# GpSimd's work in pieces of 256 columns and weights prepared a pair ahead, in a kernel of attention and two MLPs

## The chip, the cores and the metric

The kernel runs on one core of a Trainium2 chip. The metric is the time of one execution on the device in microseconds, as the median of several runs. The core has five engines with queues of their own that run side by side and meet only at semaphores: TensorE (PE, with its weight loads as PEld), VectorE (DVE), ScalarE (ACT), GpSimd (POOL) and SyncE (SP), which here issues nearly all transfers.

## The reference, cut to what matters

```python
def _attn_ref(q, k, v):                      # q, k, v: 4 x 8 x 576 x 64
    out_d = sm_attn(q_d, k_d, v_d)           # on means of 4 neighbouring tokens, repeated 4 times
    out_local = ...                          # softmax over |i - j| < 4, times v
    return out_up + out_local

def _moe_ref(x, w_in, w_out, alpha):         # x: 2304 x 512, d_ff 2048
    h = x @ w_in
    g = np.maximum(h, 0.0) + alpha * np.minimum(h, 0.0)
    return g @ w_out

def _moe2_ref(x, w_gate, w_val, w_out, rms_g):   # 2304 x 512, d_ff 1536
    rms = np.sqrt(np.mean(x * x, axis=-1, keepdims=True) + 1e-06)
    xn = x / rms * rms_g
    g = xn @ w_gate
    silu = g * (1.0 / (1.0 + np.exp(-g)))
    return silu * (xn @ w_val) @ w_out
```

The result is `_moe2_ref(_moe_ref(x))`, with x the attention's output as 2304 tokens of 512.

## The kernel before

Every product is in float32 by three matmuls of split operands: each operand is a high part (a copy to `fp32r`) and a low part (operand less high part), and hi*hi, hi*lo and lo*hi are added in PSUM. ScalarE makes the high parts and VectorE or GpSimd the low parts, so each tile that TensorE uses has passed two engines.

**First stage.** The first MLP runs in eight blocks of 288 tokens, while the attention of the next block runs between its matmuls. A block has 16 chunks of 128 hidden units. For chunk c TensorE does `up` (12 matmuls), ScalarE two relus into `pos` and `neg`, VectorE the leaky sum, ScalarE its high part `g1hi`, VectorE its low part `g1lo`, and TensorE does `down` (12 matmuls) two chunks later. `up` of chunk c waits until `neg` of chunk c - 2 is out of its PSUM bank. In the last block there is no attention any more; there the tokens of the first block of the second MLP are prepared (`first_mlp(..., last=True)`; the constants SQ0 to TOPS0_END say behind which chunk each step stands): squares on ScalarE (`norm`), their sums on GpSimd (`square_sums`), a sum over partitions on TensorE, root, inverse, `norm_scale` on VectorE, `token_sums` on GpSimd, and high and low parts of seven token operands (`token_hi`, `token_lo`).

**Second stage.** The second MLP runs in three blocks of 768 tokens. A block has six pairs of hidden chunks (18 pairs in all, n = 0 to 17, p = n % 6). One pair's 2x2 product of tokens and weights is done with seven products instead of eight (a Strassen form: sums of weight parts by `weight_sums`, sums of token parts by `token_sums`). `up2(n, k, m)` is step k of seven for gate (m = 0) or value (m = 1), six matmuls each; `down2(n, t)` is output tile t of six, also six matmuls. TensorE's order in a pair n: steps 0 to 3, output tiles 0 to 2 of pair n - 1, step 4, tiles 3 to 5 of pair n - 1, steps 5 and 6. The last pair does tiles 4 and 5 of pair 16 at its end, and then come the six tiles of pair 17.

Each engine has its own hand-written order for a pair (`pair`, `pair_end`). VectorE: `combine` adds two PSUM results, `product` multiplies silu and value, `g_lo` makes low parts, `y_sum` adds an output tile to `yacc`, `weight_lo` and `out_lo` make low parts of the next pair's gate weights and of the output weights; token and norm steps stand between. TensorE may not start output tile t before `y_sum` of tile t - 2 (two PSUM banks), nor step 0 of a pair before `silu_of(n - 1, 1)` on ScalarE (gate) and `product(n - 1, 2)` (value). GpSimd does `weight_sums(n + 1)` and the value weights' low part (`weight_lo`, one instruction over 1792 columns), and for the next block `square_sums` (p = 0) and `token_sums` (p = 4). SyncE's order for pair n: weights of pair n + 1, tokens of the next block (p = 0), stores of the last block (p = 0), output weights of pair n. The output weights have one buffer, so their load waits until pair n - 1's output tiles are done. The next block's tokens go into `xn`, from which (and from `tf`) the token operands are made, so their load waits for all seven `token_lo` of the block:

```python
            def load_block2(i):
                ...
                    sp.wait_ge(s_x2_out, 16 * NB1 + BEGUN)
                    sp.wait_ge(s_tlo, NS * i)
```

Memory of the first MLP's weights (`W_front`, `W_back`) is used again in the second stage, piece by piece as chunks are done with; waits on `s_h` and `s_g_used` say which.

## Time and profile before

| | us |
|---|---|
| median of 3 runs (1021.1 to 1025.23) | 1021.2 |
| the profiled execution | 1022.47 |
| its span, first to last instruction | 1020.4 |
| TensorE busy (94% of the span) | 963.4 |
| VectorE busy (70%) | 712.3 |
| ScalarE busy (48%) | 491.0 |
| GpSimd busy (33%) | 339.5 |

Times in the trace count from the span's start. The first stage ends and the second begins near 571 us. The rows below come from several views: who waited for whom (total, times, longest), the chain of work that ended last (start, length, what), each engine's instructions in order of time (start, length, engine, line, operation, output and inputs, shapes, count; in brackets the idle time before it and what ended it), busy time in chosen stretches with TensorE's granted clock (1.00 is the full clock), and one line's instructions with their shortest, median and longest duration. Lengths in the chain overlap less than those in the order of time, since matmuls are pipelined.

### The profile page before, as it was taken

Reading aid. Unit: us, or ns where it says so; the run is one execution under the profiler, and the core shown is the slowest. Engines: PE = TensorE matmul, PEld = TensorE weight load, DVE = VectorE, ACT = ScalarE, POOL = GpSimd, SP = SyncE. Lnnn points to the kernel's source line nnn. Section 1 sums busy time; section 2 is a strip of 40 time slices with the busy share of each in tenths; the row PEclk is TensorE's granted clock in tenths of the full one; section 3 lists DMA queues with packets and bytes.
Section 4 is the critical chain, followed back from the end, with each engine's and each line's share of the span. In section 5 each row is a group of like instructions: output and inputs, shape, how many; then the busy total and the mean of one; then the engine's idle time right before and its main releaser. Section 6 shows DMA issues by size and latency. Waiting matters only on the chain.

```text
span 1020.4 us, 19255 instructions
## 1 busy us (share of the span) xinstructions
PE 963.4 (94%) x6991; PEld 914.5 (90%) x6991; DVE 712.3 (70%) x1129; ACT 491.0 (48%) x1023; POOL 339.5 (33%) x287
## 2 busy tenths in 40 slices
PE   8889999999999999999987789998999998999996
PEld 7888999998999999999977779997999997999995
DVE  5887875865766757666448577788767888856654
ACT  6756454444444454454343565445554445445431
POOL 4665300001200021000045285466554483555510
PEclk9999999999999999999989999999999999999998
DMA  8921312013111032010210411221532321422202
GB/s 169 278 74 38 92 37 56 13 42 93 39 26 42 17 97 59 14 48 2 95 46 1 147 42 62 63 83 42 167 102 66 93 70 44 142 63 62 63 21 83
DMA packets 126032, 71.26 MB, mean 70 GB/s; under 512 B 61668, under 2 KB 115448, under 8 KB 125944
## 3 DMA queue, kind: packets, MB, share of 16 engines
q1 hardware_dynamic: 121800, 69.02, 23.9%
q10 hardware_dynamic: 4144, 1.03, 0.7%
q8 instruction: 59, 0.97, 0.4%
q14 instruction: 29, 0.24, 0.1%
HBM read 60.60 MB, written 9.44 MB: 69 GB/s over the span
## 4 chain that ended last, share of the span: by engine, by line
PE 79%; DVE 10%; issue 4%; ACT 3%; DMA 2%; POOL 2%; SPq 0%; DVEq 0%; ACTq 0%
PE banks L1509 22%; PE banks L1417 18%; PE banks L1403 16%; PE banks L1525 14%; DVE pos L1119 2%; PE banks L1384 2%; PE banks L1368 2%; PE banks L1360 1%; PE banks L1346 1%; DVE tops L1155 1%; PE banks L1355 1%; DVE g1lo L1126 1%; DMA xn<-x_scratch 1%; PE banks L1372 1%; PE banks L1389 1%
## 5 line engine op out<-in xcount | busy, mean ns | idle before, releaser
L1509 PE MATMUL banks<-tops,wst 128*128 128x384 f32 x1512 | 273.3, 338 | 7.2 <-DVE g2f L1181 5.6
L1509 PEld LDWEIGHTS banks<-tops,wst 128*128 128x128 f32 x1512 | 268.1, 191 | 10.9 <-DVE g2f L1181 5.9
L1525 PE MATMUL banks<-wo,g 128*128 128x512 f32 x648 | 159.3, 399 | 14.4 <-DVE yacc L1213 8.5
L1525 PEld LDWEIGHTS banks<-wo,g 128*128 128x128 f32 x648 | 123.2, 192 | 40.9 <-DVE yacc L1213 10.2
L1417 PE MATMUL banks<-g1hi,W_front 128*128 128x288 f32 x640 | 146.5, 305 | 1.7 <-DVE g1lo L1126 1.7
L1403 PE MATMUL banks<-xhi,W_front 128*128 128x288 f32 x640 | 144.9, 303 | 3.3 <-ACT neg L829 3.3
L1119 DVE SCALAR_TENSOR_TENSOR pos<-neg,coef,pos 128x288 f32<-128x288 f32 x128 | 82.1, 641 | 88.0 <-ACT neg L829 87.7
L828 ACT ACTIVATE pos<-banks 128x288 f32<-128x288 f32 x128 | 52.1, 407 | 131.6 <-PE banks L1403 131.4
L1403 PEld LDWEIGHTS banks<-xhi,W_front 128*128 128x128 f32 x640 | 108.5, 191 | 4.2 <-issue 3.4
L1417 PEld LDWEIGHTS banks<-g1hi,W_front 128*128 128x128 f32 x640 | 107.8, 190 | 4.3 <-issue 2.1
L835 ACT ACTIVATE g1hi<-pos 128x288 fp32r<-128x288 f32 x128 | 56.5, 441 | 99.3 <-DVE pos L1119 98.9
L1126 DVE TENSOR_TENSOR g1lo<-pos,g1hi 128x288 fp32r<-128x288 f32 x128 | 64.2, 502 | 53.1 <-ACT g1hi L835 53.1
L674 POOL TENSOR_TENSOR vd<-v 72x256 f32<-72x256 f32 x13 | 10.7, 823 | 267.9 <-DMA v<-in_v_dram 267.9
L1213 DVE TENSOR_TENSOR yacc<-yacc,banks 128x512 f32<-128x512 f32 x90 | 61.2, 684 | 54.5 <-PE banks L1525 54.4
L1403 PE MATMUL banks<-xlo,W_front 128*128 128x288 f32 x320 | 95.4, 298 | 0.0
L1417 PE MATMUL banks<-g1lo,W_front 128*128 128x288 f32 x320 | 94.8, 296 | 0.0
L711 POOL TENSOR_TENSOR wst<-wst_raw,wst 128x1792 fp32r<-128x1792 f32 x18 | 83.1, 4616 | 30.9 <-ACT wst L873 30.9
L1417 PE MATMUL banks<-g1hi,W_back 128*128 128x288 f32 x384 | 85.0, 303 | 7.3 <-DVE g1lo L1126 7.3
L1403 PE MATMUL banks<-xhi,W_back 128*128 128x288 f32 x384 | 85.2, 297 | 0.0
L701 POOL TENSOR_TENSOR wst_raw<-wst_raw 128x256 f32<-128x256 f32 x36 | 32.9, 914 | 155.8 <-DMA wst_raw<-in_moe_w_gate_dram 155.8
L899 ACT ACTIVATE g2f<-g2f 128x384 f32<-128x384 f32 x54 | 28.4, 525 | 114.1 <-DVE g2f L1181 114.1
L1417 PEld LDWEIGHTS banks<-g1hi,W_back 128*128 128x128 f32 x384 | 63.9, 189 | 9.3 <-issue 8.1
(154 smaller groups left out, 1837.5 us busy)
## 6 DMA issues: line engine op xcount, KB each, us to landing
wst_raw<-in_moe_w_gate_dram SPq DMA_DIRECT2D x36, 256.0 KB, 3.3
wst_raw<-in_moe_w_val_dram SPq DMA_DIRECT2D x36, 256.0 KB, 4.2
wo_raw<-in_moe_w_out_dram SPq DMA_DIRECT2D x36, 256.0 KB, 2.9
x_scratch<-xbuf SPq DMA_DIRECT2D x8, 576.0 KB, 3.5
xn<-x_scratch SPq DMA_DIRECT2D x3, 1536.0 KB, 7.5
out_dram<-yacc SPq DMA_DIRECT2D x18, 256.0 KB, 2.0
vwin<-in_v_dram SPq DMA_DIRECT2D x90, 51.0 KB
W_raw<-in_moe_w_in_dram SPq DMA_DIRECT2D x16, 256.0 KB, 5.4
```

The source lines that it names most:

```text
L701: pool.tensor_tensor(s3, a11, a21, ALU.subtract).then_inc(s_wst_part, 1)
L711: pool.tensor_tensor(wst[n % 2][:, 1, 1, :], wst_raw[n % 2][:, 1, 1, :], wst[n % 2][:, 1, 0, :].bitcast(f32), ALU.subtract).then_inc(s_wst ...
L828: act.activation(pos[:, c % 2, :], hb[c % 2][:, 0:TB1], ACT.Relu).then_inc(s_pos, 1)
L835: act.activation(g1hi[:, c % 3, :], pos[:, c % 2, :], ACT.Copy).then_inc(s_ghi, 1)
L899: act.activation(own, own, ACT.Silu).then_inc(s_silu, 1)
L1119: dve.scalar_tensor_tensor(out=pos[:, c % 2, :], in0=neg[:, c % 2, :], scalar=coef[:, c:c + 1], in1=pos[:, c % 2, :], op0=ALU.mult, op1=AL ...
L1126: dve.tensor_tensor(g1lo[:, c % 3, :], pos[:, c % 2, :], g1hi[:, c % 3, :].bitcast(f32), ALU.subtract).then_inc(s_glo, 1)
L1213: dve.tensor_tensor(yacc[:, t, :], yacc[:, t, :], y_b[r % 2][:, :], ALU.add).then_inc(s_yacc, 1)
L1403: last = pe.matmul(hb[c % 2][:, 0:TB1], w, x[:, t, :], start=(t + j == 0), stop=(t == KT - 1 and j == 2))
L1417: last = pe.matmul(acc[t][:, 0:TB1], w, g[:, c % 3, :], start=(c == 0 and j == 0), stop=(c == C1 - 1 and j == 2))
L1509: last = pe.matmul(bank[:, 0:TH], w, x, start=starts and t + j == 0, stop=(t == 1 and j == 2), skip_group_check=not starts)
L1525: last = pe.matmul(y_b[r % 2][:, :], g, wo[:, c, w, :], start=(c == 0 and j == 0), stop=(c == 1 and j == 2))
```

## The change

GpSimd's long instructions are cut: the value weights' low part (1792 columns) into seven of 256, each of three square sums (768) into three of 256, each of four token sums (768) into two of 384. The semaphores count the pieces, and their waits are adapted.

The output weights have two buffers, `wo[n % 2]`; the load for pair n waits for pair n - 2's output tiles, and stands ahead of the block's token load and stores. Their high part moves on ScalarE from `pair_end(n)` to `pair(n)` behind `silu_of(n, 3)`; their low part on VectorE from `pair_end(n)` to the end of `pair(n)`, behind `product(n, 2)`. For this the memory is laid out anew: token operands 0 to 3 and both weight buffers lie in the front part, operands 4 to 6 and the output weights in the back part, and waits of block 0's `token_hi` and pair 1's load follow from that.

Pair 1's weights are loaded right behind pair 0's, as soon as chunk 9 of the last block is done, and their sums and first high part come earlier. Block 0's token load stands ahead of the store of the seventh block. The norm steps of block 0 stand one chunk earlier, its scale over three chunks, the gate weights' low part at chunk 12, its token parts later by a chunk or so. In later blocks the squares stand behind `silu_of(n, 3)` and the output weights' high part; of the seven token low parts, 2 and 3 stand behind all `y_sum` of the pair p = 5, 4 at the start of the next pair, 5 behind tile 2's and 6 behind tile 5's `y_sum` there. TensorE does pair 0's first gate step ahead of the last output group of the first MLP. The final stores count one semaphore per tile.

```diff
-    SQ0, SUM0, MS0, ROOT0, RINV0, SCALE0 = 1, 5, 6, 7, (7, 8), (9, 10)
-    WHI0, WLO0 = (8, 9), 10
-    TOPS0 = {12: (0,), 13: (1,), 14: (2,), 15: (3,)}
+    SQ0, SUM0, MS0, ROOT0, RINV0, SCALE0 = 1, 4, 5, 6, (7, 8), (9, 9, 10, 11)
+    WHI0, WLO0 = (8, 9), 12
+    TOPS0 = {13: (0,), 14: (1, 2), 15: (3,)}
...
@@ sync: load_pair, load_out and the order
                 elif n == 1:
-                    sp.wait_ge(s_g_used, C1 * NB1 + BEGUN)
+                    sp.wait_ge(s_h, C1 * (NB1 - 1) + 10 + BEGUN)
+                    sp.wait_ge(s_g_used, C1 * (NB1 - 1) + 10 + BEGUN)
...
-                if n == 0:
+                if n < 2:
                     sp.wait_ge(s_g_used, C1 * NB1 + BEGUN)
                 else:
-                    sp.wait_ge(s_y, YT * n)
+                    sp.wait_ge(s_y, YT * (n - 1))
...
+            load_block2(0)
             store_block1(B - 1, 0)
-            load_block2(0)
             load_pair(0)
+            load_pair(1)
             store_block1(B - 1, 1)
             for n in range(NP):
                 i, p = n // PB, n % PB
-                if n + 1 < NP:
+                if 0 < n < NP - 1:
                     load_pair(n + 1)
+                load_out(n)
                 if p == 0 and i + 1 < NB2:
                     load_block2(i + 1)
                 if p == 0 and i > 0:
                     store_block2(i - 1)
-                load_out(n)
...
@@ gpsimd: weight_lo (square_sums and token_sums likewise) and the order
-                pool.tensor_tensor(wst[n % 2][:, 1, 1, :], wst_raw[n % 2][:, 1, 1, :],
-                                   wst[n % 2][:, 1, 0, :].bitcast(f32), ALU.subtract).then_inc(s_wst_lo[1], 1)
+                for at in range(0, WST, 2 * P):
+                    pool.tensor_tensor(wst[n % 2][:, 1, 1, at:at + 2 * P], wst_raw[n % 2][:, 1, 1, at:at + 2 * P],
+                                       wst[n % 2][:, 1, 0, at:at + 2 * P].bitcast(f32), ALU.subtract
+                                       ).then_inc(s_wst_lo[1], 1)
...
             weight_lo(0)
+            weight_sums(1)
             for n in range(NP):
                 i, p = n // PB, n % PB
+                if 0 < n < NP - 1:
+                    weight_sums(n + 1)
                 if n + 1 < NP:
-                    weight_sums(n + 1)
                     weight_lo(n + 1)
...
@@ scalar: pair_end, pair
                 g_hi(n, 0)
-                out_hi(n)
                 g_hi(n, 1)
...
                 silu_of(n, 0)
+                if n == 0:
+                    weight_hi(1, 0)
...
                 if more:
-                    weight_hi(n + 1, 0)
+                    if n > 0:
+                        weight_hi(n + 1, 0)
                     weight_hi(n + 1, 1)
-                if p == 0 and i + 1 < NB2:
-                    norm(i + 1)
                 if p == 1 and i + 1 < NB2:
                     norm_root(i + 1)
                 silu_of(n, 3)
+                out_hi(n)
+                if p == 0 and i + 1 < NB2:
+                    norm(i + 1)
                 if later_block:
                     token_hi(i + 1, 4)
                 silu_of(n, 1)
...
@@ vector: pair_end, pair
                 g_lo(n, 0)
-                out_lo(n)
                 g_lo(n, 1)
...
                 if p == 0 and i > 0:
-                    token_lo(i, 5)
-                    token_lo(i, 6)
+                    token_lo(i, 4)
...
                 y_sums(2)
-                if later_block:
-                    token_lo(i + 1, 2)
+                if p == 0 and i > 0:
+                    token_lo(i, 5)
                 combine(n, 1)
                 y_sums(3)
                 product(n, 1)
-                if later_block:
-                    token_lo(i + 1, 3)
                 y_sums(4, 5)
+                if p == 0 and i > 0:
+                    token_lo(i, 6)
...
                 if later_block:
-                    token_lo(i + 1, 4)
+                    token_lo(i + 1, 2)
+                    token_lo(i + 1, 3)
                 product(n, 2)
+                out_lo(n)
...
@@ tensor: first_mlp
                 for c in range(C1 - LAG1, C1):
+                    if last and c == C1 - 1:
+                        up2(0, 0, 0)
                     down(b, half, c)
```

## Rows read from the trace of the kernel before

**Rows 1.** TensorE's waits, whole span: who for whom, us in total, times, longest.

```profile
PE banks L1417 <- DVE g1lo L1126: 8.9, 5, 4.3
PE banks L1525 <- DVE yacc L1213: 8.5, 4, 3.6
```

**Rows 2.** TensorE's waits from 480 to 531 us.

```profile
PE banks L1403 <- ACT neg L829: 3.3, 1, 3.3
PE banks L1417 <- DVE g1lo L1126: 1.7, 1, 1.7
```

**Rows 3.** The chain that ended last: start us, length us, what.

```profile
497.30 4.99 PE banks L1417 x36
...
531.36 1.60 PE banks L1417 x12
...
639.39 12.50 PE banks L1509 x72
...
662.24 12.50 PE banks L1509 x72
```

**Rows 4.** TensorE in order of time, second stage: start us, length us, what, idle before.

```profile
571.46 10.60 PE L1509 MATMUL banks<-tops,wst 128*128 128x384 f32 x60
...
601.65 2.38 PE L1509 MATMUL banks<-tops,wst 128*128 128x384 f32 x12 [1.66 <-ACT snap L887]
...
711.26 2.93 PE L1525 MATMUL banks<-wo,g 128*128 128x512 f32 x6 [3.58 <-DVE yacc L1213]
```

**Rows 5.** Stretches: us, busy PE, PEld, DVE, ACT, POOL (count), granted clock, DMA.

```profile
516.00:522.80 6.80, 5.14 (x22) 4.83 (x22) 4.42 (x6) 2.53 (x7) 2.68 (x2) 0.50 0.01 2
...
711.30:717.30 6.00, 6.00 (x17) 5.44 (x18) 3.40 (x5) 0.63 (x2) 0.00 (x0) 0.50 0.29 87
```

**Rows 6.** VectorE and ScalarE in order of time, around block 0's tokens.

```profile
497.66 0.46 DVE L1101 TENSOR_TENSOR xbuf<-banks,od 128x288 f32<-128x288 f32 x1 [0.28 <-ACT od L812]
...
511.50 2.86 ACT L848 ACTIVATE tf<-xn 128x1536 f32<-128x1536 f32 x2 [4.09 <-DMA xn<-x_scratch]
```

**Rows 7.** Two VectorE lines: ns shortest/median/longest, first to last start us.

```profile
L1126 DVE TENSOR_TENSOR g1lo<-pos,g1hi x128: 442/457/3684, 40.2 to 569.2; 128x288 fp32r<-128x288 f32 x128
...
L1155 DVE TENSOR_TENSOR tops<-tf,tops x12: 947/955/4189, 567.3 to 869.5; 128x768 fp32r<-128x768 f32 x12
```

**Rows 8.** VectorE and GpSimd in order of time: long and short pieces.

```profile
558.39 3.68 DVE L1126 TENSOR_TENSOR g1lo<-pos,g1hi 128x288 fp32r<-128x288 f32 x1 [0.51 <-ACT g1hi L835]
...
557.53 4.23 POOL L711 TENSOR_TENSOR wst<-wst_raw,wst 128x1792 fp32r<-128x1792 f32 x1
...
583.71 0.73 POOL L703 TENSOR_TENSOR wst_raw<-wst_raw 128x256 f32<-128x256 f32 x1
...
680.56 4.07 POOL L711 TENSOR_TENSOR wst<-wst_raw,wst 128x1792 fp32r<-128x1792 f32 x1 [1.82 <-ACT wst L873]
...
699.77 1.32 POOL L703 TENSOR_TENSOR wst_raw<-wst_raw 128x256 f32<-128x256 f32 x1
```

**Rows 9.** DMA issues of the page: count, KB each, median us to landing.

```profile
x_scratch<-xbuf SPq DMA_DIRECT2D x8, 576.0 KB, 3.5
xn<-x_scratch SPq DMA_DIRECT2D x3, 1536.0 KB, 7.5
```

**Rows 10.** VectorE and SyncE in order of time, pair 6.

```profile
724.81 1.50 DVE L1155 TENSOR_TENSOR tops<-tf,tops 128x768 fp32r<-128x768 f32 x1
...
738.14 1.27 DVE L1213 TENSOR_TENSOR yacc<-yacc,banks 128x512 f32<-128x512 f32 x2
...
726.38 0.37 SPq L506 DMA_DIRECT2D xn<-x_scratch  x1
...
742.78 0.93 SPq L520 DMA_DIRECT2D wst_raw<-in_moe_w_gate_dram  x2
```

**Rows 11.** VectorE in order of time, after the last pair.

```profile
1001.77 0.55 DVE L1194 TENSOR_TENSOR g2f<-g2f,banks 128x384 f32<-128x384 f32 x1
...
1005.59 1.23 DVE L1165 TENSOR_TENSOR wo<-wo_raw,wo 128x1024 fp32r<-128x1024 f32 x1 [0.52 <-ACT wo L877]
```

More of the change, by code:

```diff
@@ L291, in attention_into_two_mlps_kernel @@
         s_yacc = sem("s_yacc")
-        s_y_out = sem("s_y_out")
+        s_y_out = [sem(f"s_y_out{t}") for t in range(YT)]
         def wait_piece(eng, n):
@@ L321, in t_slot @@
         def t_slot(j, part):
-            return tops[:, j, part, :].rearrange("p (t s) -> p t s", t=2)
+            own = tops_front[:, j, part, :] if j < 4 else tops_back[:, j - 4, part, :]
+            return own.rearrange("p (t s) -> p t s", t=2)
         def t_source(j):
@@ L536, in store_block2 @@
                     sp.wait_ge(s_yacc, YT * (PB * (i + 1) - 1) + t + 1)
-                    sp.dma_start(out[i * TB2 + t * P:i * TB2 + (t + 1) * P, :], yacc[:, t, :]).then_inc(s_y_out, 16)
+                    sp.dma_start(out[i * TB2 + t * P:i * TB2 + (t + 1) * P, :], yacc[:, t, :]).then_inc(s_y_out[t], 16)
             def after_step(b, h, kind, p, j, more):
@@ L714, in square_sums @@
             def square_sums(i):
[L715 to L721 removed]
+                for t in range(1, KT):
+                    pool.wait_ge(s_sq, 2 * i + 1 + t // 2)
+                    for j in range(3):
+                        own = slice(2 * P * j, 2 * P * j + 2 * P)
+                        if t > 1:
+                            pool.wait_ge(s_ss, 9 * i + 3 * (t - 2) + j + 1)
+                        pool.tensor_tensor(ss[:, own], tf[:, 0, own] if t == 1 else ss[:, own], tf[:, t, own], ALU.add
+                                           ).then_inc(s_ss, 1)
@@ L736, in _ @@
+                for t in range(2):
+                    pool.wait_ge(s_tc, 8 * i + 1 + t)
+                    pool.tensor_tensor(t2[:, t, :], b22[:, t, :], t1[:, t, :], ALU.subtract).then_inc(s_tc, 1)
+                for t in range(2):
+                    pool.wait_ge(s_tc, 8 * i + 5 + t)
+                    pool.tensor_tensor(t4[:, t, :], b21[:, t, :], t2[:, t, :], ALU.subtract).then_inc(s_tc, 1)
             square_sums(0)
@@ L1206, in y_sum @@
                     if i > 0:
[L1207 removed]
+                        dve.wait_ge(s_y_out[t], 16 * i)
                     else:
@@ L1433, in norm, with up2 @@
                 last.then_inc(s_ms, 1)
+            def up2(n, k, m):
+                kind, at, starts = STEPS[k]
+                i, p = n // PB, n % PB
+                bank = up_b[kind][m]
+                if k == 0:
+                    if n == 0:
+                        pe.wait_ge(s_neg, C1 * NB1 - 1 + m + BEGUN)
+                    else:
+                        pe.wait_ge((s_silu, s_g2)[m], 4 * (n - 1) + 3)
+                    pe.wait_ge(s_wst_lo[m], n + 1 if m == 0 else 7 * (n + 1))
+                if k == 1:
+                    if n > 0:
+                        pe.wait_ge(s_c, 6 * (n - 1) + m + 1)
+                    if p == 2 and i + 1 < NB2 or n == 0:
+                        pe.wait_ge(s_rms, i + 2 if n else 1)
+                if k == 2:
+                    if n == 0:
+                        pe.wait_ge(s_acc_act, 2 * NB1 + BEGUN)
+                    else:
+                        pe.wait_ge(s_c, 6 * (n - 1) + 5 + m)
+                if k == 3:
+                    pe.wait_ge(s_snap, 6 * n + 1 + m)
+                if k == 4:
+                    pe.wait_ge(s_snap, 6 * n + 5 + m)
+                if k == 5:
+                    pe.wait_ge(s_c, 6 * n + 3 + m)
+                if k == 6:
+                    pe.wait_ge(s_snap, 6 * n + 3 + m)
+                if p == 0:
+                    pe.wait_ge(s_tlo, NS * i + k + 1)
+                for t in range(2):
+                    whi, wlo = (wst[n % 2][:, m, j, at + t * P:at + (t + 1) * P] for j in range(2))
+                    xh, xl = (t_slot(k, j)[:, t, :] for j in range(2))
+                    for j, (w, x) in enumerate(((whi, xh), (whi, xl), (wlo, xh))):
+                        last = pe.matmul(bank[:, 0:TH], w, x, start=starts and t + j == 0, stop=(t == 1 and j == 2),
+                                         skip_group_check=not starts)
+                last.then_inc(s_up, 1)
             def first_mlp(b, half, group, last=False):
@@ L1524, in down2 @@
                     for j, (g, w) in enumerate(((hi, 0), (hi, 1), (lo, 0))):
-                        last = pe.matmul(y_b[r % 2][:, :], g, wo[:, c, w, :], start=(c == 0 and j == 0),
+                        last = pe.matmul(y_b[r % 2][:, :], g, wo[n % 2][:, c, w, :], start=(c == 0 and j == 0),
                                          stop=(c == 1 and j == 2))
```

113 lines of the change are left out of this document (37 added, 76 removed).

## The prediction

> **What bounds the kernel now.** I read first what TensorE waited for, then the chain that ended last, then TensorE's own order of time, and then the granted clock around the holes. The second MLP has a steady beat: pairs follow each other at 22.85 us (639.39 and 662.24), and there TensorE is the chain itself [rows 3]. 72 of its matmuls take 12.50, so one group of six (a gate or value step) takes 1.04; a pair has 14 of these, and its six output tiles share the other 8.25. Time is lost only around the steady stretches, in four places.
>
> (a) The last block of the first MLP begins at 502.30, behind the 36 matmuls before it [rows 3], and the second MLP begins at 571.46 [rows 4]: 69.2 us. It holds 32 groups of 1.60 and a norm of 0.7, 51.9. So 17.3 are lost. A hole of 3.3 waits for ScalarE's `neg`, one of 1.7 behind it for `g1lo` [rows 2], and from 516.0 to 522.8 the granted clock is 0.50, the 1.2 GHz level, which makes 5.14 us of work cost 2.6 more [rows 5]: 7.6 for the first place. The other 9.7 are the rest of the 8.9 of waits for `g1lo` [rows 1] and clock.
> (b) From 571.46 to the fourth step of pair 1 at 601.65 pass 30.2 us [rows 4], for 20 groups or 20.8: 9.4 lost.
> (c) At the two block boundaries output tiles wait for `yacc`, 8.5 us in four waits [rows 1]. Behind the longest (3.58, [rows 4]) 6.0 us of work run at 0.50 [rows 5], 3.0 lost. For the other boundary I have no clock row; between 0 and 3.0 I take 1.7. Together 13.2.
> (d) At the end the last six output tiles wait for `wo`, whose low part is ready at 1006.8, 5 us after VectorE was done with its adds at 1001.77 [rows 11].
>
> All that could be won is some 45 us.
>
> **The change part by part.**
>
> (a) First, block 0's tokens. The last attention output, which their load needs, ended at 497.66 + 0.46 = 498.1; but the load stood behind the store of the block before it, and ScalarE waited 4.09 us for it until 511.50 [rows 6]. Put ahead of that store, the load is issued near 498.3, and 7.5 later [rows 9], at 505.8, it is there before ScalarE asks at 507.4 (511.50 less 4.09). The squares and `neg` behind them come 4.1 earlier, and the hole was 3.3. GpSimd's square sums, now nine pieces, run beside VectorE and may hold it 0 to 1 us; I take 0.5 as lost. Of 7.6, 7.1 are won. The store that the load has passed is needed only at the end of the block.
>
> Then the lock of GpSimd and VectorE. `g1lo` has a median of 0.46 and a longest of 3.68 [rows 7]; the longest, from 558.39, ended 0.3 after GpSimd's 1792-column instruction that had begun before it at 557.53 [rows 8]. A piece of 256 columns takes 0.73 alone and 1.32 beside a VectorE instruction on two SBUF operands [rows 8]: the engines take turns. So VectorE waits for one piece at a time, and GpSimd in turn for VectorE. I laid out the last four chunks in such turns: on GpSimd six token sums of 384 columns (1.0 each, on the line from 0.73 for 256 to 4.07 for 1792) and seven pieces of 256; on VectorE two instructions for each chunk, the gate weights' low part and three token parts. They begin when the norm scale is done; before that was near 551 (three sums of some 2 us lie between it and 557.53), and I put it at 543, 7 for the first place and 1 for the inverse that no longer waits. Chunks 12 to 15 then have their low parts at 544.9, 549.9, 553.5 and 558.2. TensorE asks for the last three at 549.6 (502.3 + 0.5 + 0.7 + 29 groups), 551.5 and 556.1: holes of 0.3, 2.0 and 2.1. One gate group of pair 0 (1.04) now stands ahead of the last output group. That ends at 502.3 + 51.9 + 1.04 + 0.5 + 4.4 = 560.2, against 571.46 and with one group already done: 12.3 won. Bounds: no hole at all, 16.8; all but the first place as before, 7.
>
> (b) Call that end E. The weights of pair 1 are no longer late: they are loaded once chunk 9 is used up, and their sums on GpSimd are half done near E + 5, whole near E + 8. ScalarE's early conversion of the first half holds the snapshots until E + 8.3, where TensorE wants them at E + 7.5: 0.8 lost. But VectorE has four token parts after its last chunk, in turns, and copies `xbuf` only by E + 4.4. On SyncE the store follows, 3.5 to landing, and behind it the load of block 1, 7.5 [rows 9]: E + 15.5. ScalarE squares it (2.86, [rows 6]) before the `silu` of chunk 1 (0.5) that pair 1's first group needs: E + 18.9, and TensorE is ready at E + 14.4. A hole of 4.5 is longer than the 3.3 and 3.58 that half clock followed, so I count 2.5 for the clock. The fourth step comes at 18.9 + 6.3 + 2.5 = E + 27.7; 19 groups are 19.8, 7.9 lost instead of 9.4: 1.5 won (between -1 and 7; GpSimd's square sums end only just before that step).
>
> (c) A token low part has a median of 0.95 and at a boundary took 4.19 [rows 7], and the add that TensorE's last tile waited for stood behind it. Low parts 2 and 3 now stand after all six adds, and none meets a 1792-column instruction. Parts 5 and 6 stand between the adds now; I keep 1.0 at each boundary. That wins 11.2. **But part 6 of block 1 moves past something.** SyncE loads block 2 over `xn` only when all seven low parts of block 1 are done: the load went out at 726.38, right behind the last of them (724.81 + 1.50) [rows 10]. The part now stands behind the adds of tiles 4 and 5, which end at 738.14 + 1.27 = 739.4. It ends near 740.6, the load lands at 748.2, squares (2.86) and the `silu` behind them on ScalarE (0.5) end at 751.6. Pair 7's first group needs that `silu` and was due at 742.78, where pair 6's last group let SyncE go [rows 10]: a hole of 8.8 (8 to 9.5) and half clock behind it (1.5 to 3.0, I take 2.2), 11.0 lost. TensorE has nothing that it could do before it. Net 0.2 won.
>
> (d) The output weights are no longer late at the end, but their low part now stands on VectorE between the last product and the combinations. Before, the same instructions followed from 1001.77 on; what falls away is the 0.52 that VectorE waited for ScalarE's copy [rows 11]. 0.6 won (0 to 1.2). Who takes the whole wait for `wo` for won overlooks this chain.
>
> In the steady pairs I count nothing. The high part of the output weights stands before a `silu` for which ScalarE waits anyway; the low part delays a combination by some 1.2 us that TensorE asks for only in its third step, 4.2 into the next pair. Without that cover: 17 x 1.2 = 20 us. GpSimd's value low part began at 680.56 [rows 8], 14.2 into its pair (662.24 and four groups), and is wanted at 22.85 + 1.04: 9.7 us for seven pieces, which take 5.1 alone.
>
> Sum: 12.3 + 1.5 + 0.2 + 0.6 = 14.6. The profiled execution took 1022.47 (span 1020.4), 1.3 over the median of 1021.2: 1007.9 on its scale, 1006.6 on the median's. I say 1006.
>
> **The rivals.**
> One: the late tokens of block 2 cost little. Against it speaks that the wait in [rows 10] already binds; for it, that other work of VectorE's could let part 6 through earlier. 1006 - 11 = 995.
> Two: the pieces slow every pair, since each can wait for a VectorE instruction. The value low part has 9.7 us, so from 1.39 a piece on TensorE waits. At 0.73 + 0.95, with no overlap, seven take 11.8: 2.1 in each of 17 pairs, 36, or 1042; slower than before from 1.53 a piece. The 1.32 of [rows 8] is near the point; against it speaks that VectorE then mostly adds from PSUM, beside which pieces are not held.
> The Trainium skill ("SBUF — State Buffer", Who interferes with whom) says that this pair of ports is an exclusive lock: the engine that starts first keeps it for its whole instruction, and the other is fully blocked. On who waits the trace agrees (3.68 for 0.46), but 1.32 is less than both together; by the page's rule rival two has the price without overlap.
> Three: the holes in the last block grow and bring half clock, 5 and 3 us: 1014.
> Four: the pieces don't do what they say, GpSimd goes from piece to piece without letting VectorE in. Then (a) keeps 5 more of its losses: about 1012.
>
> **How the numbers follow.** Forecast 0.58 (999 to 1012), one 0.10, two 0.06, three 0.15, four 0.11. Eight in ten: from 993 (one, and half clock missing in (b)) to 1015 (three and four). About 0.5% is what a measurement of this kernel can tell from no change: faster is under 1016.1, same reaches to 1026.3. Half of three and four lies over the first edge: faster 0.81, same 0.13, slower 0.06.
>
> **What would show it.** Squares of block 0 without a wait and no half clock near 516; `g1lo` never over 1.5; TensorE's holes of the last block after chunk 12; one of 4 to 5 us at pair 1's first group behind ScalarE's squares and one of 8 to 9 at pair 7's; waits for `yacc` under 1; the last 36 matmuls still behind a hole of 5. The prediction is wrong if pair 7 starts on time (then 995) or if the beat is over 22.9 (then two).

## The result and the profile after

| | before | after | predicted |
|---|---|---|---|
| median, us | 1021.15 (4 runs, 1019.9 to 1025.23) | 1006.38 (4 runs, 1004.97 to 1009.22) | 1006 (993 to 1015) |
| profiled execution (span) | 1022.47 (1020.4) | 1005.06 (1003.3) | 1007.9 on this scale |

The ratio is 0.985, its 95% interval 0.9815 to 0.9889: about 15 us faster. Line numbers in the changed kernel are others: `up2` L1494, `down` L1441, `down2` L1551, `g1lo` L1148, `token_lo` L1176, the first chunk's `silu` L915, the squares L866, the value low part on GpSimd L720.

TensorE in order of time, changed kernel: start us, length us, what, idle before and what ended it. The counterparts are [rows 3, 4].

```profile
500.24 0.29 PE L1441 MATMUL banks<-g1hi,W_back 128*128 128x288 f32 x1
...
552.17 0.37 PE L1441 MATMUL banks<-g1hi,W_back 128*128 128x288 f32 x1 [2.00 <-DVE g1lo L1148]
...
556.86 0.37 PE L1441 MATMUL banks<-g1hi,W_back 128*128 128x288 f32 x1 [0.61 <-DVE g1lo L1148]
...
558.39 0.29 PE L1441 MATMUL banks<-g1hi,W_back 128*128 128x288 f32 x1
...
576.58 8.08 PE L1494 MATMUL banks<-tops_front,wst 128*128 128x384 f32 x36 [3.15 <-ACT g2f L915]
586.07 2.18 PE L1494 MATMUL banks<-tops_front,wst 128*128 128x384 f32 x11 [1.40 <-ACT snap L906]
...
683.55 1.66 PE L1551 MATMUL banks<-wo,g 128*128 128x512 f32 x6 [0.26 <-DVE yacc L1234]
...
697.88 1.45 PE L1494 MATMUL banks<-tops_front,wst 128*128 128x384 f32 x7 [1.12 <-issue]
...
728.04 7.82 PE L1494 MATMUL banks<-tops_front,wst 128*128 128x384 f32 x36 [8.05 <-ACT g2f L915]
736.61 2.35 PE L1494 MATMUL banks<-tops_front,wst 128*128 128x384 f32 x12 [0.75 <-ACT snap L906]
...
989.77 10.26 PE L1551 MATMUL banks<-wo,g 128*128 128x512 f32 x36 [5.17 <-DVE g L1219]
```

The same line of before for the end:

```profile
1006.96 10.31 PE L1525 MATMUL banks<-wo,g 128*128 128x512 f32 x36 [5.83 <-DVE wo L1165]
```

Cut at these marks, the time went here:

| stretch, us | before | predicted | after |
|---|---|---|---|
| last block of the first MLP, to its last output group (E) | 69.2 | 57.9 | 58.2 |
| E to pair 1's fourth step | 30.2 | 27.7 | 27.4 |
| from there to the last 36 matmuls | 405.3 | 404.5 | 403.7 |
| the last 36 matmuls | 10.3 | 10.3 | 10.3 |

After's block runs from 500.53 (500.24 + 0.29) to 558.68 (558.39 + 0.29), and one gate group of pair 0 is already done in it. The stretches together are shorter by 15.4 us. The block itself began 1.8 earlier than in the profile of before (502.3), which no part of the change touches: in the attention stage the profile of before had a stretch of half clock, and that of after had none before 553.42. Stretches, before in the first fence and after in the second: us, busy time of PE, PEld, DVE, ACT, POOL (count), granted clock, DMA.

```profile
239.53:242.94 3.41, 3.41 (x17) 3.40 (x17) 0.00 (x0) 0.99 (x4) 0.00 (x0) 0.50 0.21 48
```

```profile
7.30:553.40 546.10, 526.80 (x4785) 510.22 (x4784) 380.58 (x734) 275.73 (x718) 115.59 (x115) 1.00 0.25 64
553.42:556.83 3.41, 2.83 (x11) 2.32 (x10) 2.78 (x4) 1.23 (x3) 3.41 (x4) 0.50 0.00 0
577.31:580.72 3.41, 3.41 (x13) 3.41 (x12) 3.19 (x5) 1.97 (x3) 3.41 (x4) 0.50 0.80 245
728.04:730.91 2.87, 2.87 (x9) 2.87 (x10) 2.87 (x4) 0.23 (x1) 2.87 (x4) 0.50 1.16 318
```

So the two profiles differ by 17.4 us and the medians by 14.8: before's profile lay 1.3 above its median, after's 1.3 below.

What happens at pair 7: VectorE, SyncE and ScalarE of the changed kernel in order of time. They answer [rows 10].

```profile
716.39 1.13 DVE L1176 TENSOR_TENSOR tops_back<-tf,tops_back 128x768 fp32r<-128x768 f32 x1
728.02 0.55 DVE L1215 TENSOR_TENSOR g2f<-g2f,banks 128x384 f32<-128x384 f32 x1 [10.50 <-ACT g2f L915]
...
717.59 0.38 SPq L509 DMA_DIRECT2D xn<-x_scratch  x1
...
724.75 2.85 ACT L866 ACTIVATE tf<-xn 128x1536 f32<-128x1536 f32 x2 [10.49 <-DMA xn<-x_scratch]
727.52 0.47 ACT L915 ACTIVATE g2f<-banks 128x384 f32<-128x384 f32 x1
```

Part 6 ends at 717.52, SyncE issues the load at once, ScalarE sits idle 10.49 us for it, squares for 2.85, and only then comes the `silu` that TensorE has wanted since 719.99 (728.04 less 8.05). That is the largest single loss that is left, and the change itself made it.

### The profile page after: what moved, and what is told of

The parts are those of the page before. It is cut to its first block, busy times and chain, and to the rows that moved or that the text cites. A ratio compares the mean times of both kernels' runs of the same rounds, so it can differ in the third digit from the quotient of the medians.

```text
span 1003.3 us, 19400 instructions
## 1 busy us (share of the span) xinstructions
PE 956.1 (95%) x6991; PEld 907.4 (90%) x6991; DVE 695.9 (69%) x1129; ACT 491.3 (49%) x1023; POOL 391.3 (39%) x425
## 4 chain that ended last, share of the span: by engine, by line
PE 77%; DVE 9%; POOL 5%; issue 5%; ACT 3%; DMA 1%; SPq 0%; DVEq 0%; ACTq 0%
PE banks L1494 21%; PE banks L1441 16%; PE banks L1427 15%; PE banks L1551 15%; POOL ss L732 2%; PE banks L1408 2%; DVE pos L1141 2%; PE banks L1392 2%; PE banks L1384 1%; POOL wst L720 1%; PE banks L1370 1%; PE banks L1379 1%; PE banks L1396 1%; PE banks L1413 1%; DMA xn<-x_scratch 1%
## 5 line engine op out<-in xcount | busy, mean ns | idle before, releaser
L1494 PE MATMUL banks<-tops_front,wst 128*128 128x384 f32 x864 | 158.0, 340 | 15.7 <-ACT g2f L915 11.2
L1494 PEld LDWEIGHTS banks<-tops_front,wst 128*128 128x128 f32 x864 | 153.4, 192 | 17.8 <-ACT g2f L915 11.8
L1551 PE MATMUL banks<-wo,g 128*128 128x512 f32 x648 | 156.9, 395 | 5.5 <-DVE g L1219 5.2
L1551 PEld LDWEIGHTS banks<-wo,g 128*128 128x128 f32 x648 | 122.0, 190 | 31.4 <-issue 5.6
L1441 PE MATMUL banks<-g1hi,W_front 128*128 128x288 f32 x640 | 145.2, 303 | 0.0
L1427 PE MATMUL banks<-xhi,W_front 128*128 128x288 f32 x640 | 142.8, 300 | 0.0
L1141 DVE SCALAR_TENSOR_TENSOR pos<-neg,coef,pos 128x288 f32<-128x288 f32 x128 | 79.0, 617 | 82.1 <-ACT neg L847 81.7
L720 POOL TENSOR_TENSOR wst<-wst_raw,wst 128x256 fp32r<-128x256 f32 x126 | 117.8, 970 | 31.4 <-ACT wst L892 31.4
L1494 PE MATMUL banks<-tops_back,wst 128*128 128x384 f32 x648 | 119.0, 336 | 0.5 <-ACT snap L906 0.5
L1494 PEld LDWEIGHTS banks<-tops_back,wst 128*128 128x128 f32 x648 | 114.0, 188 | 3.7 <-ACT snap L906 0.8
L1441 PEld LDWEIGHTS banks<-g1hi,W_front 128*128 128x128 f32 x640 | 106.8, 188 | 2.3 <-issue 0.2
L1148 DVE TENSOR_TENSOR g1lo<-pos,g1hi 128x288 fp32r<-128x288 f32 x128 | 59.6, 466 | 53.1 <-ACT g1hi L853 53.1
L1441 PE MATMUL banks<-g1lo,W_front 128*128 128x288 f32 x320 | 94.1, 294 | 0.0
L1441 PE MATMUL banks<-g1hi,W_back 128*128 128x288 f32 x384 | 84.6, 302 | 2.7 <-DVE g1lo L1148 2.6
```

The costliest lines, as they stand in the source:

```text
L720: pool.tensor_tensor(wst[n % 2][:, 1, 1, at:at + 2 * P], wst_raw[n % 2][:, 1, 1, at:at + 2 * P], wst[n % 2][:, 1, 0, at:at + 2 * P].bitcas ...
L1141: dve.scalar_tensor_tensor(out=pos[:, c % 2, :], in0=neg[:, c % 2, :], scalar=coef[:, c:c + 1], in1=pos[:, c % 2, :], op0=ALU.mult, op1=AL ...
L1148: dve.tensor_tensor(g1lo[:, c % 3, :], pos[:, c % 2, :], g1hi[:, c % 3, :].bitcast(f32), ALU.subtract).then_inc(s_glo, 1)
L1427: last = pe.matmul(hb[c % 2][:, 0:TB1], w, x[:, t, :], start=(t + j == 0), stop=(t == KT - 1 and j == 2))
L1441: last = pe.matmul(acc[t][:, 0:TB1], w, g[:, c % 3, :], start=(c == 0 and j == 0), stop=(c == C1 - 1 and j == 2))
L1494: last = pe.matmul(bank[:, 0:TH], w, x, start=starts and t + j == 0, stop=(t == 1 and j == 2), skip_group_check=not starts)
```

## The experiments

**1. Parts 5 and 6 early.**

```diff
                 if p == 0 and i > 0:
                     token_lo(i, 4)
+                    token_lo(i, 5)
+                    token_lo(i, 6)
...
                 y_sums(2)
-                if p == 0 and i > 0:
-                    token_lo(i, 5)
...
                 y_sums(4, 5)
-                if p == 0 and i > 0:
-                    token_lo(i, 6)
```

> The changed kernel, with the low parts 5 and 6 of a later block's tokens put back right behind part 4 on VectorE, where the kernel before had 5 and 6. Theory (the late part 6 holds SyncE's load of block 2, and with it ScalarE's squares and pair 7's first silu): the hole of 8.05 us at pair 7's first group, the 0.75 at its fourth step and some 1.4 of half clock go, 10.2 us; up to 1.9 us come back at the boundary, where two parts of 0.95 stand ahead of the adds again. So 8 to 10 us less than the changed kernel, 996 to 998, and ScalarE no longer waits for the load there. Rival (the load is not what pair 7 waits for; the squares stand ahead of the silu on ScalarE and would hold it whenever they came): the hole shrinks by little and the time stays at 1004 to 1006.

994.9 us (993.99 to 998.77), ratio to before 0.976 (0.9727 to 0.9795): 11.4 less than the changed kernel by the medians, 9.3 by the two ratios. SyncE, ScalarE and TensorE in order of time:

```profile
703.89 0.38 SPq L509 DMA_DIRECT2D xn<-x_scratch  x1
...
712.76 2.85 ACT L866 ACTIVATE tf<-xn 128x1536 f32<-128x1536 f32 x2
...
719.23 8.83 PE L1492 MATMUL banks<-tops_front,wst 128*128 128x384 f32 x48
```

The load goes out 13.7 us earlier, the squares have no wait, and pair 7 starts without a hole, as does its fourth step (48 matmuls in one run). The stretch from pair 1's fourth step to the last 36 matmuls is 393.7 instead of 403.7. The load was the cause; the rival falls. The 1.9 that I feared at the boundary did not come: the waits for `yacc` are 0.8 in all, for 0.3 in the changed kernel.

**2. The squares behind the silu.**

```diff
                 out_hi(n)
-                if p == 0 and i + 1 < NB2:
-                    norm(i + 1)
                 if later_block:
                     token_hi(i + 1, 4)
                 silu_of(n, 1)
+                if p == 0 and i + 1 < NB2:
+                    norm(i + 1)
```

> The changed kernel, with ScalarE's squares of the next block put behind the silu of chunk 1 of the same pair, so that the next pair's first group does not wait for them. Theory (the late load costs a whole chain: squares, GpSimd's sums, the high part of the sums, and behind that on ScalarE the snapshot that the fourth step needs): the holes of 3.15 us at pair 1's first group and of 8.05 at pair 7's go, but holes of nearly their size come at the two fourth steps, 724.75 + 2.86 of squares being followed by the same sums; time 0 to 3 us less than the changed kernel, 1003 to 1006. Rival (only the place of the silu mattered, and the sums are far from late): 11 us less, 995, and no hole at the fourth steps.

1008.7 us (1006.39 to 1012.62), ratio 0.988 (0.9843 to 0.9909): nothing won, 2.3 above the changed kernel, with intervals that overlap. TensorE and ScalarE in order of time:

```profile
588.33 3.92 PE L1494 MATMUL banks<-tops_front,wst 128*128 128x384 f32 x12 [3.74 <-ACT snap L906]
...
742.67 3.65 PE L1494 MATMUL banks<-tops_front,wst 128*128 128x384 f32 x12 [9.78 <-ACT snap L906]
...
731.88 2.86 ACT L866 ACTIVATE tf<-xn 128x1536 f32<-128x1536 f32 x2 [7.87 <-DMA xn<-x_scratch]
...
741.40 0.84 ACT L870 ACTIVATE sshi<-ss 128x768 fp32r<-128x768 f32 x1 [4.57 <-POOL ss L732]
```

The holes moved to the fourth steps whole, 8.05 became 9.78: behind the late load stand squares, nine pieces of sums on GpSimd, the sums' high part, and behind that on ScalarE the snapshot. At pair 1 a hole of 2.45 stays besides, at its first value step behind GpSimd's value low part. That it would be somewhat faster was wrong; that the holes move was right.

**3. The load first, alone** (from the kernel before).

```diff
             block1(B - 1, 0, (B - 1, 1), more=False)
+            load_block2(0)
             store_block1(B - 1, 0)
-            load_block2(0)
```

> The kernel before, with one edit: the load of block 0's tokens on SyncE ahead of the store of the block before it. The prediction's first place: the hole of 3.3 us behind ScalarE's squares, the 1.7 behind it and 2.6 of half clock go, so 7.1 us less (5 to 8), near 1014, with the first MLP's last block as much shorter. Rival (the chain behind, GpSimd's token sums and weights, sets the end of that block anyway, or the hole is filled by a later one): within 2 us of the kernel before.

1015.3 us beside 1021.4 for the kernel before on that chip; ratio 0.996 (0.994 to 0.9977), 2 to 6 us, where I expected 5 to 8. TensorE in order of time:

```profile
513.27 0.38 PE L1417 MATMUL banks<-g1hi,W_front 128*128 128x288 f32 x1 [1.65 <-DVE g1lo L1126]
...
548.77 0.58 PE L1417 MATMUL banks<-g1hi,W_back 128*128 128x288 f32 x1 [4.33 <-DVE g1lo L1126]
...
564.14 2.07 PE L1509 MATMUL banks<-tops,wst 128*128 128x384 f32 x11
```

The hole of 3.3 and the half clock behind it are gone, the 1.7 behind `g1lo` stays, and the 4.33 late in the block is as long as before (its matmuls, 0.58 for 0.37, run at half clock). The block became 5.5 shorter, where my first place had 7.1: the 1.7 was not the squares' after all. It is gone in experiment 4 and in the full change, where GpSimd's square sums, which run beside that `g1lo` (1.48 us beside a sum of 1.91), are in pieces.

**4. The pieces alone** (from the kernel before: the three GpSimd routines in pieces, with their semaphore counts).

```diff
-                pool.tensor_tensor(wst[n % 2][:, 1, 1, :], wst_raw[n % 2][:, 1, 1, :],
-                                   wst[n % 2][:, 1, 0, :].bitcast(f32), ALU.subtract).then_inc(s_wst_lo[1], 1)
+                for at in range(0, WST, 2 * P):
+                    pool.tensor_tensor(wst[n % 2][:, 1, 1, at:at + 2 * P], wst_raw[n % 2][:, 1, 1, at:at + 2 * P],
+                                       wst[n % 2][:, 1, 0, at:at + 2 * P].bitcast(f32), ALU.subtract
+                                       ).then_inc(s_wst_lo[1], 1)
...
```

> The kernel before, with one edit: GpSimd's value low part, square sums and token sums of the second MLP in pieces of 256 or 384 columns, nothing moved. Theory (VectorE waits for one piece instead of a whole instruction): the g1lo waits in the first MLP's last block and the longest wait for yacc at a boundary shrink, 4 to 9 us less than the kernel before, 1012 to 1017, steady pairs unchanged at 22.85 us. Rival four of the prediction (GpSimd goes from piece to piece and VectorE gets no turn): within 2 us. Rival two (pieces too long in the steady pairs): slower than the kernel before.

1013.6 us (1010.88 to 1015.22), ratio 0.992 (0.9888 to 0.9944). TensorE at a boundary, where [rows 4] have 3.58, and at pair 1's fourth step:

```profile
703.22 1.65 PE L1534 MATMUL banks<-wo,g 128*128 128x512 f32 x6 [1.46 <-DVE yacc L1222]
...
710.57 1.65 PE L1534 MATMUL banks<-wo,g 128*128 128x512 f32 x6 [0.78 <-DVE yacc L1222]
...
601.72 4.21 PE L1518 MATMUL banks<-tops,wst 128*128 128x384 f32 x12 [4.64 <-ACT snap L896]
```

By the stretches of the table: the block 4.6 shorter, from pair 1's fourth step on 7.0 shorter (the `yacc` waits fall from 8.5 to 4.0, and no half clock follows them), but up to pair 1's fourth step 3.3 longer, since nine pieces of square sums hold up the snapshot. Rivals two and four fall.

**5. The last pair's order.**

```diff
                 y_sums(3)
                 product(n, 1)
+                if n == NP - 1:
+                    product(n, 2)
+                    out_lo(n)
+                    combine(n, 2)
+                    product(n, 3)
                 y_sums(4, 5)
```

(and the four left out behind it for that pair)

> The changed kernel, with VectorE's order in the last pair alone turned round: product of chunk 1, low part of the output weights, the last combination and its product ahead of the adds of tiles 4 and 5 of the pair before, instead of behind them. Theory (the end hole is the chain product, low part of the weights, combination, silu, product behind those adds, and not the wait for the weights): ScalarE's high part of the last gates then starts when TensorE has ended pair 16's tiles, 984.60 in the changed kernel's profile instead of 987.85, and the hole of 5.17 us becomes 1.9 (987.85 to 989.77 is what follows it); 3.2 us less than the changed kernel, 1003. Rival (the adds of tiles 4 and 5 hold up TensorE's output tiles when they come later, or the adds are the chain): within 1 us of it.

The hole is 2.03 and the last 36 matmuls take 8.60, at full clock, instead of 10.26. TensorE and ScalarE:

```profile
991.60 8.60 PE L1558 MATMUL banks<-wo,g 128*128 128x512 f32 x36 [2.03 <-issue]
...
989.67 1.58 ACT L924 ACTIVATE g<-g2f 128x768 fp32r<-128x768 f32 x2 [2.12 <-PE banks L1558]
```

ScalarE's high part now waits for pair 16's last tile, as laid out. But the median is 1005.6 (999.88 to 1006.56), ratio 0.983 (0.9782 to 0.9878), 0.8 less than the changed kernel, which did not run beside it. That is where the rival had it. The profiled run of the new order lost time elsewhere: its last block of the first MLP began 2.2 later (502.75 for 500.53), and at pair 7 it had 10.24 us of half clock for 6.83. So the order was weighed again, beside the same kernel without it (experiments 8 and 9).

**6. The value low part whole again.**

```diff
-                for at in range(0, WST, 2 * P):
-                    pool.tensor_tensor(wst[n % 2][:, 1, 1, at:at + 2 * P], ...
+                pool.tensor_tensor(wst[n % 2][:, 1, 1, :], wst_raw[n % 2][:, 1, 1, :], ...
```

> The changed kernel, with GpSimd's value low part as one instruction of 1792 columns again; square sums and token sums stay in pieces. Theory (a VectorE instruction waits for the whole of it): in the first MLP's last block one g1lo or token part takes 3 to 4 us again and the holes behind chunk 13 grow from 2.0 and 0.27 us by 1 to 3 in all: 1007 to 1010, steady pairs at 22.85. Rival one (seven pieces in turns with VectorE took 8.02 us there, one instruction 4.06, so the whole one is no worse): within 1 us of the changed kernel. Rival two of the prediction (pieces slow each pair): steady pairs shorter than 22.85 and 5 us or more less.

1017.4 us (1013.25 to 1020.85), ratio 0.995 (0.9932 to 0.9972): 11 us more by the medians, 10 by the ratios, where I expected 1 to 3. GpSimd, VectorE and TensorE in the last block, then the same three at the first boundary:

```profile
549.82 4.18 POOL L719 TENSOR_TENSOR wst<-wst_raw,wst 128x1792 fp32r<-128x1792 f32 x1
...
550.68 3.64 DVE L1146 TENSOR_TENSOR g1lo<-pos,g1hi 128x288 fp32r<-128x288 f32 x1 [0.51 <-ACT g1hi L851]
...
554.47 0.58 PE L1439 MATMUL banks<-g1hi,W_back 128*128 128x288 f32 x1 [5.17 <-DVE g1lo L1146]
...
715.99 4.43 POOL L719 TENSOR_TENSOR wst<-wst_raw,wst 128x1792 fp32r<-128x1792 f32 x1 [2.54 <-ACT wst L890]
...
717.02 4.22 DVE L1174 TENSOR_TENSOR tops_back<-xn,tops_back 128x768 fp32r<-128x768 f32 x1
...
722.82 1.84 PE L1549 MATMUL banks<-wo,g 128*128 128x512 f32 x6 [2.75 <-DVE yacc L1232]
```

`g1lo` ends at 554.32, right behind GpSimd's 554.00. So these two engines wait for each other without a semaphore. The Trainium skill ("SBUF — State Buffer", Who interferes with whom) says that the port pair which VectorE and GpSimd share is an exclusive lock, that a VectorE instruction with two SBUF inputs contends for it, and, of VectorE's 2-port modes, that whoever issues first keeps it for the whole instruction. For `g1lo`, an instruction with two SBUF inputs, the trace agrees: it began 0.86 behind GpSimd's and ended 0.32 behind it. The block is 3.8 us longer, a little over what I expected of all. What I had left out is the rest of the second stage: 12.0 us between pair 1's fourth step and the last 36 matmuls, most of them at the two boundaries, with a hole of 2.75 at each and half clock behind both. Both rivals fall: the steady beat is 22.85 here too.

**7. Parts 2 and 3 where they were** (from experiment 1).

```diff
                 y_sums(2)
+                if later_block:
+                    token_lo(i + 1, 2)
                 combine(n, 1)
                 y_sums(3)
                 product(n, 1)
+                if later_block:
+                    token_lo(i + 1, 3)
                 y_sums(4, 5)
-                if later_block:
-                    token_lo(i + 1, 2)
-                    token_lo(i + 1, 3)
                 product(n, 2)
```

> The changed kernel with parts 5 and 6 early (as in the first experiment, 994.9 us), and the low parts 2 and 3 of the next block's tokens put back between the adds of tiles 2, 3 and 4, where the kernel before had them. It tells what cured the boundary: where these parts stand, or that GpSimd's instructions are short. Theory of the prediction (both: a part of 1.0 to 1.5 us between adds delays the tile behind it): TensorE waits 1 to 3 us more for yacc at the two boundaries, 996 to 998. Rival (with short pieces the place is free): within 1 us of 994.9, and waits for yacc as in the first experiment (0.53 at pair 5's end).

998.7 us (994.56 to 1000.16), ratio 0.979 (0.975 to 0.9822), which overlaps with experiment 1's. The median is 3.8 above that one, over the 996 to 998 of my theory. In the profiles the waits for `yacc` are 1.7 in all instead of 0.8, but the 1.1 at the value step of pairs 6 and 12 is gone, and the stretch from pair 1's fourth step to the last 36 matmuls is 392.8 for 393.7. So the two profiles show one loss for another and a difference of a microsecond; the medians point the other way and their intervals overlap. What the place is worth, and its sign, stay open.

**8 and 9. Parts early and the end's order (the edits of experiments 1 and 5 together); parts early again (experiment 1).**

> The changed kernel with parts 5 and 6 early, and the last pair's order on VectorE turned round: to weigh the end beside the same kernel without it, on one chip. The order alone left the time open (999.88 to 1006.56) although its profile had the end hole at 2.03 us instead of 5.17 and the last 36 matmuls at 8.60 instead of 10.26. Theory: both of these are won in time, 3.1 to 4.8 us less than the kernel with the parts alone. Rival (the hole's end is not the end of the execution, stores and what follows hide it): within 1 us.

> The changed kernel with parts 5 and 6 early and nothing else, beside which the two others of this comparison are read: 994 to 997 us, as in the first experiment.

994.4 (990.94 to 996.22; ratio 0.972, 0.9694 to 0.9745) beside 996.4 (995.0 to 997.17; ratio 0.975, 0.9726 to 0.9767). The hole is 2.03 against 5.17 in each kernel's profile, and the medians differ by 2.0, the ratios by 2.9 us; the intervals overlap. That agrees with the 3.1 of the hole and doesn't show the 4.8; within 1 us is not ruled out. The two profiles don't settle it either. In experiment 8 the same 36 matmuls took 10.21, and the stretch ahead of them, which should be shorter by the hole, is shorter by 0.6 only (393.2 for 393.8), for in pair 5 TensorE has a wait that experiment 9 has not; what caused it stays open:

```profile
691.50 3.18 PE L1556 MATMUL banks<-wo,g 128*128 128x512 f32 x12 [2.10 <-DVE yacc L1234]
```

**10. The value low part in two halves** (from experiment 1).

```diff
-                for at in range(0, WST, 2 * P):
+                for at in range(0, WST, 7 * P):
...
```

(and the slices and the semaphore count with it)

> The changed kernel with parts 5 and 6 early, and GpSimd's value low part in two pieces of 896 columns instead of seven of 256. Theory (VectorE waits for the piece that is under way): a piece is some 2.1 us, on the line between 0.73 for 256 columns and 4.06 for 1792, so a VectorE instruction caught by one is longer by up to 2; the losses stand between those of the seven pieces and of the whole instruction (some 11 us more): 3 to 6 us more than the kernel with the parts early. Rival (it is not the length of a piece that counts, but that VectorE gets a turn at all): within 1 us of it.

1000.0 us (997.76 to 1001.91; ratio 0.978, 0.9753 to 0.98) beside 996.4: 3.7 more, as laid out. GpSimd's line in ns shortest, median, longest, and two holes of TensorE:

```profile
L720 POOL TENSOR_TENSOR wst<-wst_raw,wst x36: 2120/2138/3432, 551.8 to 951.1; 128x896 fp32r<-128x896 f32 x36
...
554.56 0.58 PE L1439 MATMUL banks<-g1hi,W_back 128*128 128x288 f32 x1 [3.29 <-DVE g1lo L1148]
...
713.98 1.27 PE L1549 MATMUL banks<-wo,g 128*128 128x512 f32 x3 [1.93 <-DVE yacc L1234]
```

The hole late in the block is 2.00 with pieces of 256, 3.29 with 896, 5.17 whole. The length of a piece is what counts.

**11. All mends together:** experiments 1 and 5, and for pair 1 the order of experiment 2 with the norm's own steps moved behind the snapshots.

```diff
                 snapshot(n, 2, 3, 1)
+                if p == 1 and i + 1 < NB2:
+                    norm_hi(i + 1)
...
                 y_sums(0, 1)
+                if p == 1 and next_block:
+                    norm_lo(i + 1)
...
+                if p == 1 and i + 1 < NB2:
+                    norm(i + 1)
                 for k in (5, 6):
```

> The changed kernel with three mends: parts 5 and 6 early, the last pair's order on VectorE turned round, and for pair 1 the squares behind the silu with the norm's high part, low part and TensorE's norm behind the snapshots and the first five tiles' worth of work, so that no snapshot waits for GpSimd's square sums. Theory: the three add up, 10 to 11.4 us for the parts, 3.2 for the end, and at pair 1 the holes of 3.15 and 1.40 with 1.7 of half clock go, less a hole of some 2.45 behind GpSimd's value low part that stands there next: 3.5 to 4; 987 to 990. Rival (late norm costs the next pair, whose second step waits for the root): pair 2's second step has a hole of 1 to 3 us and the time is 990 to 993.

991.8 us (989.77 to 993.53), ratio to before 0.972 (0.9678 to 0.9753): faster than both kernels, by 14.6 than the changed one, and 2 to 5 above what I expected. That lies in the range of the rival (990 to 993). Pair 2 took 23.86 (602.03 to 625.89) for 22.85, so 1.0 of the rival's loss is there, in small waits and not in the one hole of 1 to 3 that it had; the rest of the difference stays open. TensorE around pairs 0 and 1:

```profile
577.86 7.52 PE L1499 MATMUL banks<-tops_front,wst 128*128 128x384 f32 x42 [2.00 <-POOL wst L720]
...
593.97 3.18 PE L1556 MATMUL banks<-wo,g 128*128 128x512 f32 x12 [0.97 <-DVE yacc L1231]
...
603.57 0.62 PE L1499 MATMUL banks<-tops_front,wst 128*128 128x384 f32 x2 [0.23 <-DVE g2f L1215]
```

The holes of 3.15 and 1.40 are gone; the one behind GpSimd's value low part stands there (2.00 for the expected 2.45), and 0.97 and 0.23 are new; VectorE's late norm step now stands ahead of the adds. From E to pair 1's fourth step it is 23.2 instead of 27.4.

## Why the prediction was right

The sum of 14.6 came to 14.8 in the medians, and each of its four terms holds within 0.7. That the totals meet within 0.2 is luck: the interval of the ratio leaves 11 to 19 us, and inside (a), (b) and (c) errors cancel.

(a) **12.3 predicted, 12.0 measured**: the block took 69.2 before and 58.2 after with a gate group of 1.04 in it. ScalarE no longer waits for the tokens (SyncE's load, then the squares):

```profile
496.48 0.39 SPq L509 DMA_DIRECT2D xn<-x_scratch  x1
...
505.59 2.84 ACT L866 ACTIVATE tf<-xn 128x1536 f32<-128x1536 f32 x2
```

The turns were laid out well: holes of 0.3, 2.0 and 2.1 at chunks 13 to 15, measured 0, 2.00 and 0.61. The last is 1.8 in profiles where no half clock fell between the two (experiment 5 has 2.00, then 1.78), and the end is the same within 1 us (blocks of 58.2 to 59.1), since VectorE sets it. The split inside (a) was less good: the first place alone gives 5.5 (experiment 3), not 7.1, and the rest of the block the difference. The pieces alone give 4.6 (experiment 4); the 1.9 that are left of the 12.0 are for the new order of the chunks' steps, which no run takes by itself, or for how the edits act together. Lines of VectorE and GpSimd in ns, [rows 7, 8] for comparison:

```profile
L1148 DVE TENSOR_TENSOR g1lo<-pos,g1hi x128: 442/458/921, 40.0 to 556.3; 128x288 fp32r<-128x288 f32 x128
...
L720 POOL TENSOR_TENSOR wst<-wst_raw,wst x126: 722/742/2239, 550.7 to 957.0; 128x256 fp32r<-128x256 f32 x126
```

No `g1lo` takes 3.68 any more.

(b) **1.5 predicted, 1.8 measured.** The fourth step came at E + 27.4 (586.07 less 558.68) for E + 27.7. Behind it were the steps named: 0.52 at the snapshots for 0.8, then a hole at pair 1's first group behind ScalarE's squares, 3.15 for 4.5, and 1.7 of clock for 2.5. What I had not in the sum, only in the bounds, is 1.40 at the fourth step behind GpSimd's square sums. Experiment 2 shows that these two are one chain: without the first, the second grows. The first hole was shorter because the squares began at E + 14.6 (573.29) instead of E + 15.5: the load went out at E + 8.0 (566.69), as laid out, and took 6.6 until then, where I had 7.5. So 1.3 of hole and 0.8 of clock too many stood against 1.4 that was missing, and that (b) comes out to 0.3 is luck in part. No run takes the early load of pair 1's weights by itself; its share is read from the profiles only.

(c) **0.2 predicted, 0.9 measured** (1.6 of the third stretch, less 0.7 for the end). Of the 0.9, 1.2 is a wait ahead of the norm's matmuls in pair 1 that is gone and was not in my sum, so the boundaries and pair 7 together gave -0.3. The wait in the kernel before:

```profile
605.21 0.44 PE L1430 MATMUL banks<-sshi,ones_r 128*128 128x384 f32 x1 [1.19 <-DVE snap L1181]
```

Both halves are right. Experiment 4 shows that the pieces win at the boundaries (7.0 with the clock), and experiment 1 that the late part 6 gives it back: 8.8 of hole and 2.2 of clock predicted, 8.05, 0.75 and some 1.4 (2.87 us of work at half clock) measured, 9 to 11 of time, by ratios and medians, when it is put right (996.4 and 994.9). Rival one, which let the late part cost nothing, had 995; that is the time of the kernel in which it costs nothing, 994.9. Two things were wrong in detail. I wrote that low parts 2 and 3 behind the adds were part of the cure; experiment 7 puts them back between the adds, and the waits for `yacc` grow by 0.9 only and the 1.1 of pairs 6 and 12 go. The pieces are what is shown to be the cure (experiments 4 and 6). And at the value step of pairs 6 and 12 TensorE waits 1.12 each, which I had not: GpSimd's seven pieces run beside VectorE's token parts there. GpSimd in the changed kernel:

```profile
690.13 7.65 POOL L720 TENSOR_TENSOR wst<-wst_raw,wst 128x256 fp32r<-128x256 f32 x7 [1.82 <-ACT wst L892]
```

That is 1.09 a piece, and the step began at 697.88, right behind their end. It is rival two's mechanism, at two places instead of seventeen pairs.

(d) **0.6 predicted, 0.7 measured**: 5.17 for 5.83, and the chain behind VectorE's adds is the one described. Experiment 5 shows how it opens: with those steps ahead of the adds the hole is 2.03, the price of ScalarE's and VectorE's parts behind pair 16's last tile.

**The rivals.** Two needed 1.39 us a piece; the mean of 126 was 0.97, and the beat stayed 22.85. That pieces are not held in the steady pairs was true in part only: seven took 5.2 to 6.8 there, and 7.5 to 7.7 around the boundaries, where TensorE waited for them at the two places of (c). Three wanted holes over 4.4 in the block; they were 2.6 with 1.4 of clock behind. Four: in turns the seven took 8.0 in the block, and VectorE ran seven of its own instructions meanwhile.

## What to carry to other kernels

Where two engines exclude each other, cut the work of the one that nobody waits for into pieces as short as the waits one can afford, even if its own total grows (4.1 to 5.4 us became 5.2 to 8.0); most of the worth showed at the block boundaries, far from the place where the wait was seen first. When a step is moved later in an order, follow what its semaphore lets go on other queues: a part of 1.1 us, moved behind two adds, held a load, and with it 10 us of TensorE. And before a hole is mended by moving its last waiter, follow the late item to its next reader: the hole may only change its place.

## What the runs showed of the hardware

Whether half clock follows a hole, and which, differs between executions. The block's hole of 2.00 behind the same instructions was followed by half clock in the changed kernel (553.42 to 556.83) and in experiment 1, and not in experiments 5 and 7, where the 18 matmuls behind it ran at a granted clock of 1.00. In experiment 5 the half clock came behind the block's second hole, of 1.78; in experiment 7 the second was 1.77, and none came before 577.88. Stretches of experiment 5, then of experiment 7:

```profile
559.97:563.38 3.41, 3.41 (x14) 3.41 (x14) 3.41 (x4) 2.48 (x5) 3.33 (x3) 0.50 0.00 0
```

```profile
551.91:577.80 25.89, 20.21 (x116) 19.05 (x117) 17.43 (x19) 17.49 (x26) 23.61 (x25) 1.00 0.44 140
```

Of the eight profiles that have these pieces and this order of the block (the changed kernel and experiments 1, 2, 5, 7, 8, 9 and 11), seven have one stretch of 3.41 at half clock there, behind the first hole or the second, and one has none. The end's hole of 5.17 came with 6.83 us of half clock in the changed kernel and with 3.41 in experiment 1, with the last 36 matmuls at 10.26 and 9.91; after 2.03 they took 8.60 in experiment 5 and 10.21 in experiment 8. So a clock term of 1 to 3 us behind a hole is a chance, and in this block a likely one, not a price. It, and half clock in the attention stage as in before's profile, is the likely cause of the 4 us between runs of one kernel (1004.97 at a mean clock of 0.990, 1009.22 at 0.980); that was not tested by itself.
